# Layer two's first two products by Strassen's algorithm (Winograd's form), with the weight sums on GpSimd

### Which function is being tuned?

```python
# x: 1536 x 512, w_a and w_b: 512 x 1536, w_out: 1536 x 512, all float32
def _moe2_ref(x, w_a, w_b, w_out):
    a = x @ w_a
    b = x @ w_b
    return (a * b @ w_out).astype(np.float32)
```

### What was edited?

Tokens are worked on in two groups of 768, each in two halves of 384; the inner dimension in two halves of 256; the hidden dimension in six steps of two blocks of 128. So there are twelve steps in all. In a step each of `a` and `b` is a 2 x 2 by 2 x 2 block product, made with seven products instead of eight. Four sums of weight blocks per step and kind are made and split anew in each step: GpSimd makes the sums and the low parts, ScalarE the high parts (VectorE for the first step). Four sums of `x` blocks are made once in a group, by VectorE. Seven products go into four banks; the sums of products are made by VectorE (three on TensorE, by adding onto a bank that has been read). The output of a step goes to six token tiles in PSUM and is added by VectorE, scaled by the gate, to a sum in SBUF. Six token tiles in place of four are transposed while the experts still run. `w_a` and `w_b` come in another layout from the host.

The diff, cut to its core; first TensorE:

```diff
-            def product3(ps, left, right, first, last):
+            def product3(ps, left, right, first, last, onto=False):
...
+            PRODUCTS = ((0, A11, B11), (1, S2, T2), (2, S1, T1), (3, S3, T3), (0, A12, B21), (2, S4, B22), (3, A22, T4))
...
+            def products(kind, n):
+                x, w = x_ops(n // STEPS), weight_ops(kind, n)
+                for at, (place, left, right) in enumerate(PRODUCTS):
+                    (wait_a if kind == "a" else wait_b)(n, at)
+                    ps = bank[:, (A_BANKS if kind == "a" else B_BANKS)[place], 0:XN]
+                    for k in range(2):
+                        last = product3(ps, (w[:, 0, left, k, :], w[:, 1, left, k, :]), (x[:, 0, right, k, :], x[:, 1, right, k, :]),
+                                        k == 0 and at < 4, k == 1 and at < 4, at >= 4)
+                    last.then_inc(s_A if kind == "a" else s_B, 1)
+
+            def out_tiles(n):
+                ab, w = ab_of(n), weight_ops("o", n)
+                pe.wait_ge(s_cl, 4 * n + 4)
+                pe.wait_ge(s_wl, chunk_no["o", n] - 1)
...
+                for i in range(6):
+                    if i >= 4:
+                        pe.wait_ge(s_o, 6 * n + i - 3)
+                    half, at = i // 3, slice(i % 3 * P, i % 3 * P + P)
+                    for f in range(2):
+                        last = product3(out_bank(n, i), (ab[:, 0, f, half, at], ab[:, 1, f, half, at]), (w[:, 0, 1 - f], w[:, 1, 1 - f]),
+                                        f == 0, f == 1)
+                    last.then_inc(s_ot, 1)
...
+            products("a", 0)
+            products("b", 0)
+            for n in range(1, UNITS):
+                products("a", n)
+                if n < UNITS - 1:
+                    out_tiles(n - 1)
+                products("b", n)
+            out_tiles(UNITS - 2)
+            out_tiles(UNITS - 1)
```

GpSimd (in each step `add_weights` and `weight_low` for `a` and `b`, `weight_low` for `w_out`):

```diff
+            def weight_low(kind, n):
...
+                pool.wait_ge(s_wh, m - 1)
+                if kind == "o":
+                    raw = raw_chunk(m).rearrange("p (i n) -> p i n", i=2)
+                    pool.tensor_tensor(ops[:, 1], raw, ops[:, 0].bitcast(F32), ALU.subtract).then_inc(s_wl, 1)
+                    return
+                raw = raw_chunk(m)[:, 256:CH].rearrange("p (o k c) -> p o k c", o=3, k=2)
+                pool.tensor_tensor(ops[:, 1, 0:3], raw, ops[:, 0, 0:3].bitcast(F32), ALU.subtract).then_inc(s_wl, 1)
+                pool.wait_ge(s_sh, sums_no(kind, n) - 1)
+                sums = weight_sums(kind).rearrange("p (o k c) -> p o k c", o=4, k=2)
+                pool.tensor_tensor(ops[:, 1, 3:7], sums, ops[:, 0, 3:7].bitcast(F32), ALU.subtract).then_inc(s_sl, 1)
+
+            def add_weights(kind, n):
...
+                pool.tensor_tensor(s1, a21, a22, ALU.add).then_inc(s_pch, 1)
+                pool.tensor_tensor(s3, a11, a21, ALU.subtract).then_inc(s_sum, 1)
+                pool.wait_ge(s_pch, at + 1)
+                pool.tensor_tensor(s2, s1, a11, ALU.subtract).then_inc(s_pch, 1)
+                pool.wait_ge(s_pch, at + 2)
+                pool.tensor_tensor(s4, a12, s2, ALU.subtract).then_inc(s_sum, 1)
```

VectorE, the sums of products and the output (ScalarE copies the first product of each kind, makes the high parts of `a * b` and of the weights):

```diff
+            def make_a(n):
+                sum_u2("a", n)
+                if n >= 1:
+                    ab_low(n - 1, 3)
+                sum_u4("a", n)
...
+                dve.tensor_tensor(a_sb[:, 0], part(A_BANKS[3]), u4_sb[:, :], ALU.add).then_inc(s_a, 1)
...
+                dve.tensor_tensor(a_sb[:, 2], part(A_BANKS[2]), u2_sb[:, :], ALU.add).then_inc(s_a, 1)
...
+                dve.tensor_tensor(a_sb[:, 3], part(A_BANKS[3]), u2_sb[:, :], ALU.add).then_inc(s_a, 1)
...
+                    dve.scalar_tensor_tensor(out_acc[:, i], out_bank(n, i), gate2[:, t:t + 1], out_acc[:, i],
+                                             ALU.mult, ALU.add).then_inc(s_o, 1)
...
+            for n in range(1, UNITS):
+                make_a(n)
+                if n < UNITS - 1:
+                    for i in range(6):
+                        add_out(n - 1, i)
...
+                make_b(n)
```

More of the change, by code:

```diff
@@ L34, in attention_moe_gate @@
     E, _, F = w1.shape
-    FF = w_a.shape[1]
+    FF = w_out.shape[0]
     TILES = T + E - 1
@@ L237, in attention_moe_gate @@
         y_bank, last_y_bank = bank[:, 5, :], bank[:, 4, :]
[L238 to L241, removed]
+        early_x2T_ps = [bank[:, 6, :], bank[:, 7, :]]
+        late_x2T_ps = [bank[:, 0, :], bank[:, 1, :]]
+        x_sums_ps = [bank[:, 1, :], bank[:, 2, :]]
+        A_BANKS, B_BANKS = (0, 1, 2, 3), (6, 7, 4, 5)
         spare_ps = bank[:, 5, :].rearrange("p (a q) -> p a q", q=P)
@@ L345, in attention_moe_gate @@
         s_grow = sem("gates_written")
-        s_g2 = [sem(f"squared_gates_landed{i}") for i in range(3)]
+        s_g2 = [sem(f"squared_gates_landed{i}") for i in range(2)]
         s_trd = sem("token_columns_done")
@@ L373, in over_pairs, with y_tiles_for, raw_chunk, chunk_landed @@
             body(PAIRS - 1)
[L376 to L382, removed]
+        FIRST_X2 = 9
+        assert T == 12 and FIRST_X2 + 8 <= TILES
+        def y_tiles_for(t):
+            return min(TILES, ((t + 1) * P - 1 + (E - 1) * P) // P + 1)
+        chunk_no = {("a", 0): 0, ("b", 0): 1}
+        for n in range(1, UNITS):
+            for key in (("a", n), ("o", n - 1), ("b", n)):
+                chunk_no[key] = len(chunk_no)
+        chunk_no["o", UNITS - 1] = len(chunk_no)
+        def raw_chunk(m):
+            return stage[:, m % 3]
+        def chunk_landed(eng, m):
+            eng.wait_ge(s_st[m % 3], (EXPERT_CHUNKS // STAGES + m // 3 + 1) * 16)
+        def sums_no(kind, n):
+            return 2 * n + (kind == "b")
+        def weight_ops(kind, n):
+            if kind == "o":
+                return wo_last if n == UNITS - 1 else wo_ops
+            if kind == "b":
+                return wb_last if n == UNITS - 1 else wb_ops
+            return wa_ops
+        def weight_sums(kind):
+            return wa_sums if kind == "a" else wb_sums[:, :]
+        A22, A11, A12, S1, S2, S3, S4 = range(7)
+        B11, B21, B22, T1, T3, T2, T4 = range(7)
+        def x_ops(G):
+            return x_second if G else x_first
+        def ab_of(n):
+            return ab_last if n == UNITS - 1 else ab_ops
+        X2_AT = {0: (6, 7), 1: (8,), 2: (9,), 3: (10,), 4: (11,)}
+        AB_BLOCKS = ((1, 1), (0, 0), (0, 1), (1, 0))
+        AB_READY = (4, 5, 7, 9)
+        AB_PLACE = (1, 0, 2, 3)
+        def ab_bank(e):
+            return bank[:, B_BANKS[AB_PLACE[e]], 0:XN]
+        def out_bank(n, i):
+            return bank[:, (0 if n == UNITS - 2 else 4) + i % 4, :]
         def static(j):
@@ L426, in over_tiles, with x2T_ps, x_raw_block @@
                 body(j, j % 2)
[L429 to L436, removed]
         def by_k(ap):
             return ap.rearrange("p (k q) -> p k q", q=P)
+        def x2T_ps(t):
+            if t < STEPS:
+                return early_x2T_ps[t % 2]
+            return late_x2T_ps[1 if t == 7 else 0]
+        def x_raw_block(j, half):
+            return x_raw[:, half, 2 * j:2 * j + 2, :]
         def y_landed(eng, tiles):
@@ L559, in _, with load_weights @@
                     sp.dma_start(gate_rows.rearrange("(p t) o -> p (t o)", p=P), gate[:, :]).then_inc(s_grow, 16)
[L560 to L563, removed]
+            def load_weights(kind, n):
+                m = chunk_no[kind, n]
+                if m < 3:
+                    sp.wait_ge(s_cv, EXPERT_CHUNKS - STAGES + m + 1)
+                elif m < 5:
+                    sp.wait_ge(s_wl0, m - 2)
+                else:
+                    sp.wait_ge(s_wl, m - 4)
+                    sp.wait_ge(s_sum, 2 * len([k for k, at in chunk_no.items() if 2 <= at <= m - 3 and k[0] != "o"]))
+                src = {"a": w_a, "b": w_b, "o": wo_v}[kind][n % STEPS]
+                sp.dma_start(raw_chunk(m).rearrange("p (i n) -> p i n", i=2) if kind == "o" else raw_chunk(m), src).then_inc(s_st[m % 3], 16)
+            load_weights("a", 0)
+            load_weights("b", 0)
+            for n in range(1, UNITS):
+                load_weights("a", n)
+                load_weights("o", n - 1)
+                load_weights("b", n)
+            load_weights("o", UNITS - 1)
             for par in range(2):
@@ new lines, in add_weights @@
+            def add_weights(kind, n):
+                m = chunk_no[kind, n]
+                raw, sums = raw_chunk(m), weight_sums(kind)
+                a21, a22, a11, a12 = (raw[:, i * 256:i * 256 + 256] for i in range(4))
+                s1, s2, s3, s4 = (sums[:, i * 256:i * 256 + 256] for i in range(4))
+                at = 2 * (sums_no(kind, n) - 2)
+                chunk_landed(pool, m)
+                if n >= 2:
+                    pool.wait_ge(s_sl, sums_no(kind, n - 1) - 1)
+                else:
+                    pool.wait_ge(s_sl0, 1 + (kind == "b"))
+                pool.tensor_tensor(s1, a21, a22, ALU.add).then_inc(s_pch, 1)
[4 more added lines that the diff above has]
```

(306 more changed lines are left out.)

404 lines of the change are left out of this document (169 added, 235 removed).

### What does the profiler show before the change?

The page is one execution under the profiler, slowest core; times in us unless marked ns, Lnnn a source line. Parts: engine busy times, 40 slices in busy tenths (PEclk is TensorE's granted clock), DMA queues, the critical chain, the costliest instruction groups (busy, mean ns, idle before and its releaser), DMA issues.

```text
span 802.8 us, 13176 instructions
## 1 busy us (share of the span) xinstructions
PE 793.5 (99%) x4412; PEld 674.5 (84%) x4413; DVE 458.2 (57%) x716; ACT 362.8 (45%) x740; POOL 364.8 (45%) x311
## 2 busy tenths in 40 slices
PE   8999999999999999999999999999999999999997
PEld 5899999999997788888888888888888888888886
DVE  5988988988997989999866004532212122121211
ACT  7877877877886343434343543111212111121112
POOL 6798898898891355455454534000411002010001
PEclk9999999999999999999999999999999999999999
DMA  7473453453332577877767304300101000010001
GB/s 199 119 192 96 126 166 95 133 157 98 100 101 74 191 243 213 252 243 248 240 198 236 101 28 115 109 0 14 40 1 53 1 14 13 1 53 0 1 1 52
DMA packets 48666, 86.62 MB, mean 108 GB/s; under 512 B 17857, under 2 KB 19905, under 8 KB 48625
## 3 DMA queue, kind: packets, MB, share of 16 engines
q1 hardware_dynamic: 41888, 69.36, 29.9%
q0 software_dynamic: 3856, 11.33, 4.9%
q10 hardware_dynamic: 2880, 5.39, 1.8%
HBM read 73.29 MB, written 11.30 MB: 105 GB/s over the span
## 4 chain that ended last, share of the span: by engine, by line
PE 79%; issue 16%; DVE 2%; POOL 1%; DMA 1%; ACT 0%; POOLq 0%; DVEq 0%
PE bank L1754 9%; PE bank L1684 9%; PE bank L1473 8%; PE bank L1653 7%; PE bank L1651 7%; PE bank L1652 7%; PE bank L1691 4%; PE bank L1758 4%; PE bank L1436 4%; PE bank L1457 4%; PE bank L1490 4%; PE bank L1492 3%; PE bank L1514 2%; PE bank L1698 2%; PE bank L1396 2%
## 5 line engine op out<-in xcount | busy, mean ns | idle before, releaser
L1360 DVE TENSOR_TENSOR ab_raw<-bank,a_sb 128x512 f32<-128x512 f32 x35 | 24.2, 691 | 183.9 <-PE bank L1653 183.9
L409 DVE CAST w_split<-stage 128x1024 fp32r<-128x1024 f32 x68 | 69.9, 1029 | 68.2 <-PE bank L1691 52.7
L1096 DVE TENSOR_TENSOR pT_lo<-bank,pT_hi 128x384 fp32r<-128x384 f32 x192 | 99.7, 550 | 9.4 <-ACT pT_hi L846 9.0
L846 ACT ACTIVATE pT_hi<-bank 128x384 fp32r<-128x384 f32 x192 | 87.7, 491 | 36.1 <-PE bank L1473 33.3
L1128 DVE TENSOR_REDUCE neg_max<-bank 128x1 f32<-128x768 f32 x96 | 91.4, 953 | 17.6 <-PE bank L1457 17.0
L413 DVE TENSOR_TENSOR w_split<-stage,w_split 128x1024 fp32r<-128x1024 f32 x72 | 99.3, 1383 | 2.3
L1473 PE MATMUL bank<-ident,probs 128*128 128x128 f32 x576 | 94.2, 277 | 0.3 <-DVE pT_lo L1096 0.3
L717 POOL TENSOR_TENSOR hT_lo<-hT_raw,hT_hi 128x512 fp32r<-128x512 f32 x38 | 54.5, 1435 | 78.1 <-ACT hT_raw L921 77.9
L866 ACT ACTIVATE probs<-bank,neg_max 128x768 f32<-128x768 f32 x96 | 86.8, 904 | 5.9 <-DVE neg_max L1128 5.1
L981 ACT ACTIVATE a_sb<-bank 128x512 f32<-128x512 f32 x35 | 20.9, 597 | 131.9 <-PE bank L1653 131.9
L1473 PEld LDWEIGHTS bank<-ident,probs 128*128 128x128 f32 x576 | 74.8, 151 | 6.2 <-issue 0.8
(11 more groups left out here) (269 smaller groups left out, 1768.1 us busy)
## 6 DMA issues: line engine op xcount, KB each, us to landing
stage<-w SPq DMA_DIRECT2D x64, 512.0 KB, 4.5
q_raw<-qT SPq DMA_DIRECT2D x32, 192.0 KB, 3.7
k_raw<-kT SPq DMA_DIRECT2D x32, 192.0 KB, 3.9
sorted_y<-y_sb ACTq DMA_DIRECT2D x19, 257.0 KB, 5.2
q_pair<-qT SPq DMA_DIRECT2D x8, 384.0 KB, 4.3
v_raw<-v_keys SPq DMA_DIRECT2D x16, 192.0 KB, 4.0
stage<-w_a SPq DMA_DIRECT2D x6, 512.0 KB, 4.8
stage<-w_b SPq DMA_DIRECT2D x6, 512.0 KB, 4.5
```

The costliest lines, as they stand in the source:

```text
L846: act.activation(pT_hi[:, half, part * GT:(part + 1) * GT, j * P:(j + 1) * P], pT_ps[part].rearrange("p (k q) -> p k q", q=P), ACT.Copy).t ...
L1096: dve.tensor_tensor(pT_lo[dst], pT_ps[part].rearrange("p (k q) -> p k q", q=P), pT_hi[dst].bitcast(F32), ALU.subtract).then_inc(s_pl, 1)
```

### What were the times without the change?

| | before |
|---|---|
| time, median of 3 runs | 804.94 us (804.75 to 804.97) |
| span of the profiled execution | 802.8 us |
| TensorE matmul busy | 793.5 us (99%), 4412 instructions |
| TensorE weight load busy | 674.5 us (84%) |
| VectorE busy | 458.2 us (57%) |
| ScalarE busy | 362.8 us (45%) |
| GpSimd busy | 364.8 us (45%) |
| chain that ended last | PE 79%, issue 16%, VectorE 2%, GpSimd 1%, DMA 1% |

### Faster or slower?

| | before | after |
|---|---|---|
| time, median | 804.85 us (804.73 to 804.97, 4 runs) | 784.27 us (783.88 to 784.54, 4 runs) |
| span of the profiled execution | 802.8 us | 782.4 us |
| TensorE matmul busy | 793.5 us, 4412 instructions | 771.8 us, 4532 instructions |
| TensorE weight load busy | 674.5 us | 685.5 us |
| VectorE / ScalarE / GpSimd busy | 458.2 / 362.8 / 364.8 us | 571.8 / 404.5 / 546.6 us |

A forecast was written before the change was run, and what follows sets the result against it. Layer two was taken as bound by TensorE, its matmuls falling from 294.8 to 272.4 us. 804.9 less 22.4 is 782.5 us, plus 1.8 for waits: 784.3 us, range 781.5 to 788.5.

The forecast's parts named there:

- TensorE binds layer two: Layer two, roughly the last 300 us: TensorE busy in every slice; 384 columns take 0.173 us, weight load hidden.
- The sum: Layer two's matmuls: 294.8 us before, 272.4 after, 22.4 less, giving 782.5 us; 1.8 us added for waits.
- The allowance: 1.8 us added to 782.5 us for waits at layer two's start, between steps and in the tail.
- The transposes only move: Token tile transposes were claimed only to move, with no saving or cost counted for them.
- GpSimd and VectorE fit beside it: Each layer-two step: GpSimd about 16.6 us and VectorE 14.1 us, both beside TensorE's 22.7 us.
- The first group's `x` operands are ready before the experts end: Before layer two: VectorE needs some 25 us, is idle 51 us before 491.62; last input there by about 470.
- The strongest way to be slower: Layer two: SBUF sharing stretches GpSimd by 1.6 to 26.6 us a step, ending near 828 us; any slower result 0.05.
- Hardly a wait: Layer two: weights and banks come free half a step or more ahead of use, so hardly a wait was expected.

### Why was the prediction right?

The forecast was 784.3 us (781.5 to 788.5); 784.27 was measured. The main cause is the number of columns that TensorE streams: seven block products in place of eight. Putting an eighth back and nothing else gave 809.32 us, 25.05 us more for 144 matmuls whose step in the trace is 0.1733 us (24.96 us). Everything else in the change together costs a little: with eight products the kernel is 0.6% slower than the one before (interval 0.43 to 0.77%).

- **TensorE binds layer two, and a matmul of 384 columns takes what lies on the line between 256 and 512.** Right. Forecast 0.173 us, measured 0.1733, weight loads hidden (each is 0.188 us long, but overlapped). Twelve steps of 84 such matmuls and 36 of 512 make 272.6 us, against 294.1 before: 21.4 us less.
- **The sum.** It said 22.4 us less from the matmuls, and put 1.8 us on top for waits. The first is 1.0 too large. It rests on 1248 matmuls of 512 columns and 96 of 256 before, where the trace has 1272 and 48 (0.3 us), and on steps rounded to 0.227 and 0.173 us (0.7). The allowance was about right in size and wrong in kind: TensorE has no wait in layer two. Its place was taken by that 1.0, by 0.4 us more than before in layer two beyond matmuls and transposes, which the rows do not resolve, by a start of the changed part that was 0.5 us later in the profiled run without a cause in the code, and by 0.1 in the tail: 2.0 together. (The spans differ by 20.4 us, the medians by 20.6.) With the eighth product back, the profiled run reached layer two another 1.3 us later, so a shift of 0.5 is one that runs make by themselves. That the total agrees to 0.03 us is luck.
- **The transposes only move.** Right: two of the token tiles went from layer two into the experts' part, 0.9 us each way.
- **GpSimd and VectorE fit beside it.** Right. GpSimd's step was put at 16.6 us and is 16.8. There is luck in that: 0.7 us for a sum of 256 elements is half of the 1.44 for 512, and the line through 1.44 and 2.39 for 1024, from which the 1.9 for 768 comes, would give 0.96. The 1.44 was a mean with stretched operations in it (below). VectorE's step was put at 14.1, and by its rows it is 18 x 0.555 + 6 x 0.75 = 14.5. With GpSimd's sums of weights cut from 256 columns to 8 the time is 783.96 us, the same.
- **The first group's `x` operands are ready before the experts end.** Right: ready at 485.8 us, needed at 501.93.
- **The strongest way to be slower, GpSimd stretched by 1.6 for contention with VectorE, 828 us.** It did not come: its operations of 1024 elements took 2.40 us in layer two beside a busy VectorE, 2.39 before. The Trainium skill ("SBUF — State Buffer", Who interferes with whom) says that the two engines share one pair of SBUF ports, which VectorE takes in its two-port modes and, for reading, with two SBUF inputs; VectorE's operations in layer two have at most one tensor from SBUF and the other from PSUM, and the trace agrees. The stretch itself is real where VectorE reads two SBUF tensors; rows of it stand below. The price of 828 us was too low, though: with GpSimd's work made up to 27.1 us a step the kernel took 847.02 us. The steady step did become 27.1 us, near the 26.6 of the forecast, but the gathers and scatters, over 7 us each time, then came on top, with the half clock after the waits.
- **"Hardly a wait" held with less room than it seemed.** By the sum GpSimd had 5.9 us a step free. With 5.2 us of that used up, the time rose by 10.4 us to 794.67. The ordinary steps still fitted; the two blocks of gathers and scatters no longer did.

GpSimd beside VectorE in the experts' part of the kernel before, where both subtract tensors that lie in SBUF (start us, duration us, from its timelines):

```profile
402.49 1.29 POOL L711 TENSOR_TENSOR xT_lo<-xT_raw,xT_hi 128x512 fp32r<-128x512 f32 x1 [1.71 <-ACT xT_raw L911]
...
365.40 1.23 DVE L413 TENSOR_TENSOR w_split<-stage,w_split 128x1024 fp32r<-128x1024 f32 x1
365.50 2.27 POOL L711 TENSOR_TENSOR xT_lo<-xT_raw,xT_hi 128x512 fp32r<-128x512 f32 x1 [1.82 <-ACT xT_raw L911]
...
377.83 1.29 POOL L711 TENSOR_TENSOR xT_lo<-xT_raw,xT_hi 128x512 fp32r<-128x512 f32 x1 [1.68 <-ACT xT_raw L911]
377.88 2.32 DVE L413 TENSOR_TENSOR w_split<-stage,w_split 128x1024 fp32r<-128x1024 f32 x1
```

Alone, at 402.49, GpSimd's operation takes 1.29 us. Begun 0.1 us behind VectorE's it takes 2.27, 1.76 times as long; begun just ahead, it takes 1.29 and VectorE's takes 2.32 in place of 1.23. So a stretch beyond the forecast's 1.6 happens in this program, and layer two escapes it because VectorE reads PSUM there. That this is the reason is read from the rows; no run changed where VectorE reads.

### What carries over to other kernels?

Where one engine is busy without a gap, a change that cuts its work is worth the instructions it cuts times their start-to-start distance, read at two sizes from the trace; the fixed part (13.3 ns here) says what smaller tiles give back. Other engines may take on work for nothing as long as each one's sum for a step, with its occasional blocks in the steps where they fall, stays under the binding engine's step. Look for those blocks and for what stands behind them in program order on a third engine, since that is where slack runs out first.

### What did the runs show of the hardware that was not expected?

- A wait of TensorE costs more than its length. After 3.35 us idle the granted clock fell to 0.50 (1.2 GHz) for some 3 us, and after 2.29 us idle it did so too; each time 1.7 us went to the clock. In the steady steps with 2.41 us of wait it was some 1.6 us. When another engine sets the rhythm, this second part is free, as the step stays that engine's 27.1 us; after a single wait it is lost.
- GpSimd's two-input operations have a fixed part of 0.19 us here: 0.74 us for 256 elements, 1.85 for 768, 2.40 for 1024, which is 2.16 ns an element. The Trainium skill ("GPSIMD Engine Reference", 3.1 Elementwise) gives about 2.6 cycles an element at 1.2 GHz for two inputs, by an estimate from that 2.17 ns; the trace agrees.
- GpSimd and VectorE hold each other up, whole operations long, when both read two tensors from SBUF, and whichever begins first keeps its own time: 2.27 us for 1.29 on the one side, 2.32 for 1.23 on the other.
